# Another order of loads and products in the opening of a fused attention and mixture kernel

**Profiler page.** How to read it: one execution, slowest core, us unless ns; L and a number is a source line. 1 busy time by engine, 2 the same in 40 slices (tenths; PEclk the granted TensorE clock), 3 DMA queues, 4 the chain that set the end, 5 groups by cost and what they waited for, 6 DMA issues and landing times.

```text
span 893.6 us, 17304 instructions
## 1 busy us (share of the span) xinstructions
PE 832.3 (93%) x7079; PEld 613.8 (69%) x7079; DVE 370.8 (41%) x793; ACT 261.5 (29%) x539; POOL 88.1 (10%) x91
## 2 busy tenths in 40 slices
PE   7675999999999999999999999999999999999863
PEld 5564777777787777778777777777777777775422
DVE  5252544444444444444544454444433334333203
ACT  4253642322332333232323222322222212221003
POOL 2112741001010101010101010100000000001000
PEclk9788899999999999999999999999999999999798
DMA  9975500203002300320030203020006000039896
GB/s 156 295 202 132 160 15 1 55 20 62 1 22 54 61 1 8 60 56 13 8 60 17 52 2 68 8 48 1 14 8 219 1 1 1 1 113 410 296 381 215
DMA packets 135591, 73.65 MB, mean 82 GB/s; under 512 B 106832, under 2 KB 129360, under 8 KB 135504
## 3 DMA queue, kind: packets, MB, share of 16 engines
q1 hardware_dynamic: 132208, 71.73, 28.4%
q10 hardware_dynamic: 3296, 0.74, 0.4%
HBM read 63.01 MB, written 4.72 MB: 76 GB/s over the span
## 4 chain that ended last, share of the span: by engine, by line
PE 85%; SPq 6%; DMA 3%; DVE 2%; issue 1%; ACT 1%; DVEq 0%; ACTq 0%
PE ph L1683 12%; PE ph L1685 10%; PE ph L1684 10%; PE ph L1692 6%; PE po L1704 6%; PE po L1683 6%; PE po L1725 5%; PE po L1685 5%; PE po L1684 5%; PE po L1692 3%; PE pair L1599 3%; PE pc L1627 2%; DMA v<-in_moe_w_dram 2%; PE pc L1633 2%; SPq L745 2%; PE pair L1581 1%
## 5 line engine op out<-in xcount | busy, mean ns | idle before, releaser
L1052 ACT ACTIVATE fT<-ph 128x512 f32<-128x512 f32 x128 | 76.5, 597 | 326.4 <-PE ph L1692 326.4
L1683 PE MATMUL ph<-w_hi,x_hi 128*128 128x512 f32 x384 | 168.2, 438 | 0.0
L1685 PE MATMUL ph<-w_lo,x_hi 128*128 128x512 f32 x384 | 151.4, 394 | 0.0
L1684 PE MATMUL ph<-w_hi,x_lo 128*128 128x512 f32 x384 | 150.9, 393 | 0.0
L1332 DVE TENSOR_SCALAR h_tok<-ph,pn 128x512 f32<-128x512 f32 x128 | 96.0, 750 | 87.0 <-PE ph L1685 86.2
L1683 PEld LDWEIGHTS ph<-w_hi,x_hi 128*128 128x128 f32 x384 | 72.4, 189 | 47.1 <-issue 36.9
L1683 PE MATMUL po<-w_hi,x_hi 128*128 128x512 f32 x192 | 84.4, 440 | 0.0
L1685 PEld LDWEIGHTS ph<-w_lo,x_hi 128*128 128x128 f32 x384 | 72.3, 188 | 16.7
L1332 DVE TENSOR_SCALAR h_tok<-po,pn 128x512 f32<-128x512 f32 x64 | 48.0, 751 | 80.9 <-PE po L1685 80.9
L1684 PEld LDWEIGHTS ph<-w_hi,x_lo 128*128 128x128 f32 x384 | 72.9, 190 | 8.6
L1052 ACT ACTIVATE fT<-po 128x512 f32<-128x512 f32 x64 | 38.2, 597 | 133.8 <-PE po L1692 133.8
(11 more groups left out here) (278 smaller groups left out, 1057.0 us busy)
## 6 DMA issues: line engine op xcount, KB each, us to landing
v<-in_moe_w_dram SPq DMA_DIRECT2D x16, 1536.0 KB, 11.2
w_raw<-in_moe_w_dram SPq DMA_DIRECT2D x4, 1536.0 KB, 9.4
w_raw<-in_moe_w_dram SPq DMA_DIRECT2D x8, 768.0 KB, 6.9
w<-in_moe_w_dram SPq DMA_DIRECT2D x4, 1536.0 KB, 9.5
q_in<-in_q_dram SPq DMA_DIRECT2D x48, 96.0 KB, 2.7
v_in<-in_v_dram SPq DMA_DIRECT2D x48, 96.0 KB, 2.6
k_in<-in_k_dram SPq DMA_DIRECT2D x47, 96.0 KB, 2.6
f_in<-in_f_logit_dram SPq DMA_DIRECT2D x43, 96.0 KB, 2.6
```

The source lines that it names most:

```text
L1052: a.activation(fT[n % F_RING][:].rearrange("p j t -> p (j t)"), h_bank[n % 3][:], ACT.Copy).then_inc(f_taken, 1)
L1683: t.matmul(bank, xh, w_hi[c][:, kk, :], start=(kk == 0), stop=False)
L1684: t.matmul(bank, xl, w_hi[c][:, kk, :], start=False, stop=False)
L1685: mm = t.matmul(bank, xh, w_lo[c][:, kk, :], start=False, stop=(kk == KT - 1))
```

**Timings so far.**

| what | before |
|---|---|
| time, median of 3 runs | 895.8 us (891.54 to 896.38) |
| profiled execution, its own time | 895.36 us |
| its span, first to last instruction | 893.6 us |
| TensorE (PE) busy | 832.3 us, 93% |
| VectorE busy | 370.8 us, 41% |
| ScalarE busy | 261.5 us, 29% |
| GpSimd busy | 88.1 us, 10% |
| mean granted clock of TensorE | 0.968 |

**Task.**

```python
f = 1.0 / (1.0 + np.exp(-f_logit))
for t in range(S):
    state = f[:, :, t, :, None] * state + np.einsum('bhd,bhe->bhde', k[:, :, t], v[:, :, t])
    y[:, :, t] = np.einsum('bhd,bhde->bhe', q[:, :, t], state)
...
# first mixture: p = probs / (sum + 1e-9)
for e in range(E):
    out += p[:, e:e + 1] * (np.maximum(x @ w1[e], 0.0) @ w2[e])
# second mixture, x is the output of the first
logits = x @ phi
d = softmax of logits over the rows; slot_input = d.T @ x
slot_out = per expert, relu(slot_input @ w1) @ w2
return (softmax of logits over the slots) @ slot_out
```

**Patch.** The list of the opening is shorter: attention goes up to unit 3, with the splits `w0` and `w1` inside it, and the regular loop starts at unit 4 instead of 6. Weights up to the fourth chunk of `w1` are issued by ScalarE (`W`), three chunks of `w1` first; `w2` follows during unit 4, and SyncE loads the last four chunks of `w1` after unit 5. Six chunk products (three chunks of two tiles) follow unit 4; `w2 @ phi` and the turns follow in units 5 and 6. The turned `w2` lies in other buffers. Turns and logits go in tile order, up to two a chunk, until they have caught up, so a bank and a slot are looked up in a table (`Order`). The steps a, b, c and d of a tile stand within 3 chunks instead of 5. A third v buffer and a second sums buffer are dropped, and all clamps run on VectorE.

```diff
 OPENING = (
-    "G0 L0 G1 L1 C0 D0 B1.0 A1.0 B1.1 A1.1 k1.0 T0 P0 S0 q1.0 T1 P1 Z1.1 S1 N3 G2 Y0 V0 T2 P2 T3 L2 G3 S2 S3 P3 "
-    "Y1 E0 L3 Y2 Y3 C2 D2 F0 B3.0 B3.1 X0 T4 A3.0 S4 P4 A3.1 Z3.0 Z3.1 t0 Y4 T5 t1 p0 G4 S5 P5 Q0 t2 v0 p1 "
-    "L4 K4 t3 v1 p2 M4"
+    "G0 L0 G1 L1 C0 D0 B1.0 A1.0 B1.1 A1.1 k1.0 T0 P0 S0 q1.0 T1 P1 Z1.1 S1 N0 W0 W1 W2 Y0 V0 T2 P2 T3 G2 w0 L2 S2 S3 P3 "
+    "Y1 E0 C2 Y2 Y3 F0 D2 Q0 w1 G3 L3"
 )
-LAG = 6
+LAG = 4
 FILL = {
-    6: ("t4 v2 p3", "t5 v3 p4 w0", "t6 v4 p5", "", ""),
-    7: ("t7 v5 p6 w1", "v6 p7 w2", "v7", "1", "1"),
-    8: ("2", "2", "2", "", "2"),
-    9: ("2", "2", "2", "1", "1"),
+    4: ("", "", "W3 W4 W5 W6 2 w2 4", "W7", ""),
+    5: ("t0 t1 p0", "t2 v0 p1", "t3 v1 p2", "v2 p3", ""),
+    6: ("t4 v3 p4", "t5 v4 p5 w3 w4", "t6 v5 p6 w5", "t7 v6 p7 w6", "v7 w7"),
+    7: ("1", "1", "2", "1", "1"),
+    8: ("1", "2", "2", "", "1"),
+    9: ("1", "1", "1", "", "1"),
 }
...
+FIRST = [(i, c) for c in range(3) for i in range(2)]
...
+    def add_two():
+        for _ in range(2):
+            n = turn_order[added[0]]
+            steps.append(("J", n, None))
+            added[0] += 1
+            if n % CHUNKS == CHUNKS - 1:
+                at, i = begun[0], n // CHUNKS
+                planned[at + 1, 0] = ("a", i, None)
+                planned[at + 1, 1] = ("b", i, None)
+                planned[at + 2, 0] = ("c", i, None)
+                planned[at + 2, 1] = ("d", i, 0)
+                planned[at + 3, 1] = ("d", i, 1)
...
+            def load_weights(k):
+                what, x = [("w1", 0), ("w1", 1), ("w1", 2), ("w2", 0), ("w2", 1), ("w2", 2), ("w2", 3), ("w1", 3)][k]
+                if what == "w1":
+                    e, h = divmod(x, PARTS)
+                    act.dma_start(w_raw[x][:], w1_dram[e, :, :, h * FC:(h + 1) * FC]).then_inc(w1_v1_in[x], 16)
+                else:
+                    act.dma_start(w2_raw[x][:], w2_dram[x]).then_inc(w2_in[x], 16)
...
-            load_w2(0)
...
             def load_beside(u):
                 if u == 0:
                     sp.wait_ge(qd_done, 2)
                     load_q(2)
+                    flag_read[0] = read_flag(0)
+                    sp.dma_start(dp[:], probs.rearrange("(i p) e -> p i e", p=P)).then_inc(small_in, 16)
+                if u == 1:
                     load_v(2)
-                    flag_read[0] = read_flag(0)
-                    load_w2(1)
+                    next_gates(3)
                 if u == 2:
-                    load_w2(2)
-                if u == 3:
-                    load_w2(3)
-                    load_w(0)
-                if u == 4:
-                    load_w(1)
-                    load_w(2)
-                if u == 5:
-                    load_w(3)
-                    load_w(4)
-                if u == 6:
-                    load_w(5)
-                    load_w(6)
-                    load_w(7)
+                    sp.dma_start(phi_sb[:], phi.rearrange("(k p) s -> p k s", p=P)).then_inc(phi_in, 16)
...
                 if u % 2:
                     next_loads(u)
+                if u == 5:
+                    for c in range(E, CHUNKS):
+                        load_w(c)
```

More of the change, by code:

```diff
@@ L53, in token @@
     return (w[0], int(number), int(f) if f else None)
-def chunk_steps(n):
-    steps = []
[L59 to L78, removed]
@@ L81, in first_stage, with chunk_order, split_x @@
[L81 to L91, removed]
+FIRST = [(i, c) for c in range(3) for i in range(2)]
+def chunk_order():
+    order = list(FIRST)
+    for i in range(TILES):
+        order += [(i, c) for c in range(CHUNKS) if (i, c) not in FIRST]
+    return [CHUNKS * i + c for i, c in order]
+def first_stage():
+    order = chunk_order()
+    turn_order = list(range(TILES * CHUNKS))
+    steps = []
+    halves, split, begun, turned, added = [1], [0], [0], [0], [0]
+    done = set()
+    planned = {}
+    def split_x():
+        while split[0] < TILES and split[0] // 3 < halves[0]:
+            old = split[0] - X_RING
+            if old >= 0 and any(CHUNKS * old + c not in done for c in range(CHUNKS)):
+                return
@@ L92, in split_x, with turn_one @@
             steps.append(("x", split[0], None))
             split[0] += 1
-    def chunks(count):
[L97 to L101, removed]
+    def turn_one():
+        n = turn_order[turned[0]]
+        steps.append(("I", n, None))
+        turned[0] += 1
+    def add_two():
[10 more added lines that the diff above has]
+                planned[at + 3, 1] = ("d", i, 1)
@@ new lines, in chunk @@
+    def chunk():
+        h = begun[0]
+        n = order[h]
+        for kk in range(3):
+            steps.append(("H", n, kk))
+            if (h, kk) in planned:
+                steps.append(planned[h, kk])
+        done.add(n)
+        if h >= len(FIRST):
+            for _ in range(2):
+                if turn_order[turned[0]] in done and turn_order[turned[0]] != n:
+                    turn_one()
+                    if turned[0] - added[0] >= 3:
+                        add_two()
+        late = h - (TILES * CHUNKS - 22)
+        if late in (0, 4, 8):
+            steps.append(("m", late // 4, None))
+        if n % CHUNKS == CHUNKS - 1:
+            split_x()
+        begun[0] += 1
@@ L103, in fill @@
+    def chunks(count):
+        for _ in range(count):
+            if begun[0] < TILES * CHUNKS:
+                chunk()
     def fill(what):
@@ L109, in fill @@
                 steps.append(token(w))
[L111 to L115, removed]
+    steps.extend(token(w) for w in OPENING.split())
     for u in range(LAG, UNITS):
@@ L128, in first_stage @@
         if u % PER_HALF == 0:
-            steps.extend((kind, u // PER_HALF - 1, None) for kind in "EF")
+            if u > LAG:
+                steps.extend((kind, u // PER_HALF - 1, None) for kind in "EF")
             halves[0] = u // PER_HALF
-            split_x(begun[0] // CHUNKS)
+            split_x()
         if u % 2 and m + 2 < UNITS // 2:
@@ L147, in first_stage @@
     halves[0] = HALVES
[L148 to L152, removed]
-    return steps
+    split_x()
+    chunks(TILES * CHUNKS)
+    while turned[0] < TILES * CHUNKS:
+        turn_one()
+        if turned[0] - added[0] >= 3:
+            add_two()
+    while added[0] < TILES * CHUNKS:
+        add_two()
@@ new lines, in first_stage, with __init__, take_bank @@
+    for at in sorted(planned):
+        if at[0] >= TILES * CHUNKS:
+            steps.append(planned[at])
+    return steps
+class Order:
+    def __init__(self, steps):
+        self.h, self.i, self.acc = {}, {}, {}
+        self.slot, self.slot_after = {}, {}
+        self.bank, self.bank_after = {}, {}
+        self.own_bank = {}
+        self.tile_first, self.tile_last, self.chunk_first = {}, {}, {}
+        free = [(0, k) for k in range(RING)]
+        uses = []
+        turned = [n for kind, n, _ in steps if kind == "I"]
+        for at, (kind, n, f) in enumerate(steps):
+            if kind == "t" and f is None and n == CHUNKS - 1:
+                uses += [("t", k) for k in range(3)]
+            if kind == "H" and f == 0:
+                self.take_bank(uses, ("H", n))
+            if kind == "H" and f == 2:
+                self.h[n] = len(self.h) + 1
+                i, c = divmod(n, CHUNKS)
+                self.tile_first.setdefault(i, n)
+                self.chunk_first.setdefault(c, n)
+                self.tile_last[i] = n
+                self.slot_after[n], self.slot[n] = free.pop(0)
+            if kind == "I":
+                self.i[n] = len(self.i) + 1
+                place = uses.index(("H", n))
+                self.own_bank[n] = place < len(uses) - 3
+                if self.own_bank[n]:
+                    self.take_bank(uses, ("I", n))
+                else:
+                    uses[place] = ("HI", n)
+                    self.bank["I", n] = self.bank["H", n]
+                    self.bank_after["I", n] = None
+            if kind == "d":
+                self.acc[n, f] = len(self.acc) + 1
+                for c in range(4 * f, 4 * f + 4):
+                    free.append((self.acc[n, f], self.slot[CHUNKS * n + c]))
+    def take_bank(self, uses, use):
+        k = len(uses)
+        self.bank[use] = k % 3
+        self.bank_after[use] = uses[k - 3] if k >= 3 else None
+        uses.append(use)
@@ L183, in build @@
     STEPS = first_stage()
+    ORDER = Order(STEPS)
     base = (nc.sbuf_base + 31) // 32 * 32
@@ L223, in build @@
     x_raw = at("x_raw", [P, KT, BLK], F32, r_xraw)
-    w2_raw = [at(f"w2_raw{e}", [P, FT, DM], F32, r_w + (3 + e) * V_PART) for e in range(E)]
-    w2T = [at(f"w2T{i}", [P, KT, FC], F32, r_w + (3 + E) * V_PART + i * W_PART) for i in range(2)]
+    w2_raw = [at(f"w2_raw{e}", [P, FT, DM], F32, r_w + (4 + e) * V_PART) for e in range(E)]
+    assert CHUNKS == 4 + E and W_PART == F_RING * FC * 4
+    w2T = [at(f"w2T{i}", [P, KT, FC], F32, a) for i, a in enumerate((r_ht + (RING - 3) * FC * 4, r_ft))]
```

(105 more changed lines are left out.)

20 lines of the change are left out of this document (3 added, 17 removed).

**Effect.** The edit cost 2.4% of the run time.

The changed kernel takes 915.66 us (median of 4 runs, 914.3 to 919.26), the kernel before 896.05 us beside it (4 runs). The ratio is 1.0237, with a 95% interval of 1.0193 to 1.0281: slower by some 20 us, where 881 us were forecast. One run of a later version, 1034.47 us at a mean granted clock of 0.742 where its other runs had 0.977 or 0.978, is left out of that version's median.

A forecast was written before the change was run, and what follows sets the result against it. Opening bound by data and queues, afterwards by a full TensorE. Of about 30 us at stake, 12 to 16 stay as new waits: 895.8 - 15 = 881 us, 8 times in 10 between 871 and 891.

The forecast's parts named there:

- the three that it named: New waits in the opening: ScalarE stops for its own issues, GpSimd splits w1 between small sums, last w1 chunks land just when needed.
- The two holes of before would close: TensorE, 35 to 100 us: 27.6 us idle, mostly in two holes behind weight loads; idle time removed is time gained.
- 3 us for the clock: In the windows of the two holes the granted clock averages 0.61 and 0.76, estimated to cost another 3 us.
- 12 to 16 us of new waits: In the changed opening, 12 to 16 us of about 30 us at stake are kept as new waits.
- Splits on GpSimd cost their own 3.45 us: In the opening GpSimd splits w1 between the small sums, at 3.45 us a chunk.
- The closer softmax chain just fits: Per tile, TensorE's 0.27 us transpose and VectorE's 0.19 us copy just fit within about 0.7 us of products.
- strongest rival: Softmax chain stalls TensorE 0.7 us in each of 24 tiles (17 us), holes stay half open: near 901 us; no separate chance.
- The chance of 0.05 for a slower kernel: Whole kernel: slower given 0.05, within 0.5% 0.09, faster by over 0.5% 0.86.

**Why the prediction was wrong.**

The changed kernel took 915.7 us against 896.1 us before, 2.4% slower (1.0193 to 1.0281); 881 us had been forecast.

**The main cause** is two things that the change did besides its main idea, and together they account for the whole loss. It set the softmax steps of each tile closer, and it put the last four chunks of `w1` behind the small loads of unit 5 in SyncE's queue. With only the old spacing restored from the second tile on, the ratio to the kernel before fell from 1.0237 to 1.0134. With only two chunks of `w1` issued after unit 4 instead, it fell to 1.0154. With both, it was 1.0012.

Two terms of the forecast's sum failed. It put the new waits of the opening at 12 to 16 us, and the three that it named came to 29.3 us in the trace (19.7, 5.4 and 4.2). It put the closer softmax steps at nothing, and they cost about 10 us.

**The two holes of before would close: half right.** The forecast took the 27.6 us that TensorE idled between 35 and 100 us, added 3 us for the clock, and kept half. Its reading, that weights stood ahead of small loads, fits what followed: in those 65 us TensorE idled for 20.5 us after the change, 7.3 of them already in a new hole. But that hole made the first 140 us worse, with 41.9 us of idle time instead of 33.75 us. The gain was to be had. With both side changes undone, all splits of `w1` on VectorE, the last chunk split later, k and q of the fifth quad loaded sooner and the third chunk split ahead of the w2 issues, the same new order idles 19.7 us there, and the kernel takes 880 us, 0.9824 of the kernel before (0.9795 to 0.9853).

**12 to 16 us of new waits: mis-sized, and this is the step that failed in the opening.** Three waits were named, and none was followed to the end. The last `w1` chunks were said to land just when needed. SyncE could issue the first of them at 96.1 us only; ScalarE, working in order, stood 12.0 us for it, with `kd` of the next unit behind. TensorE idled 19.7 us. With two of these chunks issued after unit 4, that hole was 9.6 us. The forecast read where the loads stand in the diff but not what else SyncE has ahead of them in unit 5: the last rows, which attention had ready only at 87.5 us, and then four groups of small loads. ScalarE's own issues were also named. It stood 7.2 us in three of its w2 issues, so the split of the third chunk came late and TensorE waited 4.2 us. In a later version that wait was 4.5 us; with this split ahead of the issues it was gone, and the ratio fell from 0.9878 to 0.9824.

**Splits on GpSimd cost their own 3.45 us: the wrong price.** They cost VectorE the same time. With a split running, `pn` on 96 columns took 3.42 us, and TensorE waited 5.4 us behind it; `kd` took 3.51 us and `qd` 3.77 us. On VectorE a split takes 1.75 us, and with all splits moved there those operations took 0.26, 0.56 and 0.56 us. That edit alone brought the changed kernel from 1.0237 to 1.0182 of the kernel before. In the kernel before it moved nothing measurable (0.9986, 0.9961 to 1.0011): there one wait of TensorE, of 2.2 us, stood behind such an operation, and in the new order `pn`, `kd` and `qd` all stand ahead of such waits. The Trainium skill has this in "SBUF — State Buffer", section "Who interferes with whom": a VectorE instruction with two inputs in SBUF contends with a GpSimd instruction that reads SBUF. The traces agree, and operations with one input in PSUM kept their time: the two state sums `st` took 0.43 us beside a split in the kernel before, as elsewhere.

**The closer softmax chain just fits: wrong, a term put at nothing.** The forecast compared the transpose (0.27 us) and the copy (0.19 us) with 0.7 us of products, read in a stretch without attention. In 12 of the 24 tiles work of attention stands there. VectorE then has that work ahead of the copy, in one case 2.3 us of mask and states (0.96 + 0.43 + 0.44 + 0.44), and TensorE waits 0.4 to 1.6 us: 12.5 us over the run, with two short waits in the tail. The close spacing by itself, put into the kernel before, costs 10 us (1.0123, 1.0089 to 1.0157). The forecast had a stall of this chain in its strongest rival, at 0.7 us in each tile, 17 us in all, and with the holes half open: near 901 us. That the chain stalls was right there, but even the rival still counted on a gain in the opening, and the kernel came out 15 us above it. The chance of 0.05 for a slower kernel was far too low for a term that was read at one place only.

**Not settled.** The single gains of spacing and load add up to 17 us, and together they gave 20 us; the intervals allow both numbers, so the 3 us between them need no cause. That making the last chunk's split inside unit 7 helps (0.9955 to 0.9911) is likely, with intervals that just overlap. Of the sooner k and q it is open how much came from the wait and how much from the clock.

**What to carry to other kernels.**

On a kernel whose main engine is full, ask of every moved step what stands ahead of it in the order of each engine that it passes, in the worst place of the schedule and not in the cleanest; a spacing that fits alone fails behind another stage's work. A load moved off one queue can still come late because of what it waits behind in another, and an engine that issues large loads is not there for its arithmetic meanwhile. When a change with a sound idea comes out slower, undo its side changes one by one: here two side changes cost 2.3%, and the new order, with them undone and four waits taken away, came out 1.8% ahead of the old one.

**What the runs showed of the hardware.**

- A VectorE operation with two operands in SBUF, or a clamp (`TENSOR_SCALAR`) from SBUF to SBUF, doesn't merely slow down beside a GpSimd `TENSOR_TENSOR`: in these traces it ends 0.1 to 0.4 us after the GpSimd instruction. `pn` began 0.11 us after a split of 3.42 us and took 3.42 us instead of 0.26; the clamp took 3.25 us in the kernel before, where its median is 0.46 us.
- It goes the other way too. In the kernel before with the splits moved to VectorE, a GpSimd subtraction on 192 columns (`total_lo`) began 0.55 us after a split of 1.99 us on VectorE and took 1.90 us; in the changed kernel it took 0.59 us.
- ScalarE's issue of a 1.5 MB load took 0.39 us for the first, and 7.2 us for the next three (9.4 us in a later version), with the DMA engines at a share of 0.79 (46 to 50 us) and 1.06 (50 to 54 us). The engine began no arithmetic in that time.
- In the hole of 19.7 us TensorE's granted clock was down to 0.50 (100 to 110 us, no products at all). It was 0.59 from 110 to 120 us, with products from 112.4 us on, and full from 120 us on: the same 24 products with phi took 0.86 us before the hole and 1.51 us behind it.
